# One-core attention and mixture kernel: q and k split as one 128-row tile, two heads per store, SyncE's transfers rearranged

**Profiler page.** How to read it: one execution, slowest core, us unless ns; L and a number is a source line. 1 busy time by engine, 2 the same in 40 slices (tenths; PEclk the granted TensorE clock), 3 DMA queues, 4 the chain that set the end, 5 groups by cost and what they waited for, 6 DMA issues and landing times.

```text
span 1338.7 us, 22129 instructions
## 1 busy us (share of the span) xinstructions
PE 1271.8 (95%) x7777; PEld 1144.4 (85%) x7777; DVE 651.9 (49%) x1258; ACT 560.6 (42%) x987; POOL 522.2 (39%) x373
## 2 busy tenths in 40 slices
PE   5999999999985699999999999998999999999998
PEld 4999999999852599898898989997998999999997
DVE  7999999999823311112121111214545445444443
ACT  3888888888853133333333333342221112111111
POOL 1777777777740243524434353454421101000000
PEclk9999999999988699999999999999999999999999
DMA  5434434443240232424333241445321102000000
GB/s 118 89 94 106 91 93 99 98 97 89 60 155 0 87 127 94 139 83 142 114 122 125 94 156 65 141 133 156 104 64 48 34 14 71 16 0 24 16 1 24
DMA packets 117483, 113.31 MB, mean 85 GB/s; under 512 B 74736, under 2 KB 84528, under 8 KB 117424
## 3 DMA queue, kind: packets, MB, share of 16 engines
q1 hardware_dynamic: 103552, 77.37, 21.1%
q0 software_dynamic: 6080, 19.93, 4.7%
q10 hardware_dynamic: 7792, 15.21, 3.1%
HBM read 81.90 MB, written 19.92 MB: 76 GB/s over the span
## 4 chain that ended last, share of the span: by engine, by line
PE 83%; DVE 8%; issue 3%; ACT 2%; POOL 2%; SPq 1%; DMA 1%; DVEq 0%; ACTq 0%
PE h_ps L650 32%; PE y_ps L669 11%; PE y_ps L667 11%; PE y_ps L668 10%; PE o_acc L533 4%; PE ring L494 3%; PE ring L507 3%; PE ring L495 2%; PE ring L508 2%; DVE k_parts L936 2%; PE t_ps L628 2%; DVE neg_max L906 1%; ACT probs L735 1%; PE logits_t_ps L575 1%; DVE q_lo L934 1%
## 5 line engine op out<-in xcount | busy, mean ns | idle before, releaser
L650 PE MATMUL h_ps<-x_hi,region_a 128*128 128x384 f32 (+1 forms) x1408 | 340.1, 314 | 2.9 <-DVE x_lo L1053 2.9
L1149 POOL TENSOR_TENSOR probs_lo<-probs,probs_hi 128x576 fp32r<-128x576 f32 x160 | 226.2, 1422 | 89.2 <-ACT probs_hi L743 89.0
L650 PEld LDWEIGHTS h_ps<-x_hi,region_a 128*128 128x128 f32 x1408 | 244.9, 189 | 8.9 <-DVE x_lo L1053 3.5
L650 PE MATMUL h_ps<-x_lo,region_a 128*128 128x384 f32 (+1 forms) x704 | 219.7, 312 | 0.0
L1063 DVE SCALAR_TENSOR_TENSOR h_lo<-h_ps,h_hi 128x256 fp32r<-128x256 f32 (+1 forms) x128 | 62.9, 491 | 319.0 <-ACT h_hi L829 297.4
L832 ACT ACTIVATE h_hi<-act_out 128x384 fp32r<-128x384 f32 (+1 forms) x112 | 53.7, 479 | 309.6 <-DVE act_out L1072 303.3
L667 PE MATMUL y_ps<-region_b,h_hi 128*128 128x512 f32 x448 | 176.0, 393 | 1.4 <-DVE h_lo L1078 1.4
L668 PE MATMUL y_ps<-region_b,h_hi 128*128 128x512 f32 x448 | 176.3, 394 | 0.0
L669 PE MATMUL y_ps<-region_b,h_lo 128*128 128x512 f32 x448 | 176.0, 393 | 0.0
L1135 POOL TENSOR_TENSOR region_b<-stage,region_b 128x1024 fp32r<-128x1024 f32 x40 | 95.8, 2395 | 168.4 <-ACT region_b L724 168.3
L829 ACT ACTIVATE h_hi<-h_ps 128x256 fp32r<-128x256 f32 (+1 forms) x128 | 56.0, 437 | 243.6 <-PE h_ps L650 232.1
(11 more groups left out here) (168 smaller groups left out, 2435.9 us busy)
## 6 DMA issues: line engine op xcount, KB each, us to landing
stage<-in_moe_w SPq DMA_DIRECT2D x56, 512.0 KB
expert_rows<-rows_out ACTq DMA_DIRECT2D x8, 768.0 KB, 3.8
q_hi<-q_hi SPq DMA_DIRECT2D x32, 160.0 KB
k_ones<-k_parts SPq DMA_DIRECT2D x32, 160.0 KB
qk_nat<-in_q SPq DMA_DIRECT2D x32, 128.0 KB, 2.7
qk_nat<-in_k SPq DMA_DIRECT2D x32, 128.0 KB, 2.7
v_nat<-in_v SPq DMA_DIRECT2D x16, 256.0 KB, 2.9
early<-in_moe_w SPq DMA_DIRECT2D x16, 256.0 KB, 3.1
```

Source lines behind the costliest of these rows:

```text
L650: mm = pe.matmul(h_ps[:, c % 2, 0:width], wt, x[kind][:, cc, :], start=(n == 0), stop=(n == 3 * C - 1))
L1149: pool.tensor_tensor(probs_lo[:, m % 4, :], probs[:, m % 4, :], probs_hi[:, m % 4, :].bitcast(F32), ALU.subtract).then_inc(lo_done, 1)
```

**Starting point.**

| what | before |
| --- | --- |
| time, median of 3 runs (lowest, highest) | 1343.21 us (1340.16, 1345.26) |
| time of the profiled execution | 1340.4 us |
| its span | 1338.7 us |
| busy over the span: PE, DVE, ACT, POOL | 1271.8, 651.9, 560.6, 522.2 us |
| busy in the stretch 162 to 224 us of attention, 62 us: PE, PEld, DVE, ACT, POOL | 60.44, 56.35, 57.44, 52.21, 46.94 us |
| granted TensorE clock in that stretch | 1.00 |
| DMA share and rate in it | 0.43, 101 GB/s |
| packets under 512 B, of all | 74736 of 117483 |

**Reference program.**

```python
# q, k, v: (4, 8, 576, 64); tau = 0.02
scores = scale * np.matmul(q, k.transpose(0, 1, 3, 2))
thresh = np.max(scores, axis=-1, keepdims=True) - tau
scores = np.where(scores >= thresh, scores, -1000000000.0)
scores = scores - np.max(scores, axis=-1, keepdims=True)
attn = np.exp(scores)
attn = attn / (np.sum(attn, axis=-1, keepdims=True) + 1e-09)
x = np.matmul(attn, v)            # 32 heads, each 576 x 64
x = x.transpose(0, 2, 1, 3).reshape(2304, 512)
x = moe(x)                        # 8 experts, 512 -> 1024 -> 512, top 2 of each row
out = moe2(x)                     # 512 -> 2048 -> 512
```

**Modification.** q and k are rounded in one ScalarE instruction over 128 partitions into `q_hi2`, and the rests are formed in one VectorE instruction into `k_parts`. Two transfers then bring k's rounded part and q's rest to `k_ones` and `q_lo`, and two later ones, two slots on, bring the copies that fill the other halves of `q_hi2` and `k_parts`. The rows of `q_lo` that were zeroed by a transfer for each head are now zeroed once, and the maxima use two other rows, so that the tile has 68 rows where it had 66 in the transposed product. Outputs are stored for two heads together, with 512 bytes in each run where there were 256, from the memory of `stage`. Loads of v and of the first expert's weights move to other slots.

```diff
         max_rest = sb("max_rest", [P, NT])
-        max_cols = sb("max_cols", [P, NT, D + 2], F32R)
+        max_cols = sb("max_cols", [P, NT, D + 4], F32R)
         ident_r = sb("ident_r", [P, P], F32R)
-        zero_rows = sb("zero_rows", [2, P])
         probs = sb("probs", [P, 4, S])
...
         rden = sb("rden", [P, NT])
-        x_head = sb("x_head", [P, 2, NT, D])
+        x_head = stage[:, :, :].rearrange("p r n -> p (r n)")[:, 0:4 * NT * D].rearrange("p (b t g d) -> p b t g d", b=2, t=NT, g=2)
         ring = ps("ring", [P, 3, 2, 512])
...
         v_in = [sem(f"v_in{i}") for i in range(2)]
-        qk_turned = sem("qk_turned"); q_hi_done = sem("q_hi_done"); k_hi_done = sem("k_hi_done")
+        qk_turned = sem("qk_turned"); qk_hi_done = sem("qk_hi_done")
+        parts_in = [sem(f"parts_in{i}") for i in range(2)]
         copies_in = [sem(f"copies_in{i}") for i in range(2)]
...
             return c // NT + 3 if c % NT == 1 else None
+        def copied_in(i, c):
+
+            return c // NT + 3 if c % NT == 3 else None
+
         def max_rows_in(i, c):
...
                 wait(sp, qk_turned, h0 - U + 2)
-                for src, col in ((qh, 0), (kh, D)):
-                    for g in range(2):
-                        sp.dma_start(qk_nat[:, pair, g, 0:FULL, col:col + D],
+                for g in range(2):
+                    for n, src in enumerate((qh, kh)):
+                        sp.dma_start(qk_nat[:, pair, g, 0:FULL, n * D:n * D + D],
                                      src[bass.ds(h0 + g, 1), 0:FULL * P, :].rearrange("h (p t) d -> p (h t) d", p=P)).then_inc(qk_in[pair], 16)
                 sp.wait_ge(padded, 1)
-                for src, col, at in ((qh, 0, 0), (kh, D, 0), (kh, D, TAIL)):
-                    sp.dma_start(qk_nat[at:at + TAIL, pair, :, FULL, col:col + D],
+                for n, src, at in ((0, qh, 0), (1, kh, 0), (1, kh, TAIL)):
+                    sp.dma_start(qk_nat[at:at + TAIL, pair, :, FULL, n * D:n * D + D],
                                  src[bass.ds(h0, 2), FULL * P:S, :].rearrange("h p d -> p h d")).then_inc(qk_in[pair], 16)
...
                 j = c % NT
+                if c in (0, 2 * NT) and has(i, 0, NH, U) and has(i, U, NH, U):
+                    load_pair(i, U if c == 0 else U + 2)
+                if c in (NT, 3 * NT) and has(i, 0, NH, U) and has(i, U, NH, U):
+                    load_v_pair(i, U if c == NT else U + 2)
+                if c == 3 * NT and has(i, 1, NCH, 1):
+                    wait(sp, first_w_lo, i * 2)
+                    sp.dma_start(first_layer_part(early, i + 1), w1[0].rearrange("(c p) f -> p c f", p=P)[:, :, span(i + 1, P)]).then_inc(first_w_in, 16)
+                    sp.dma_start(second_layer_part(early, i + 1), w2[0, span(i + 1, P), :]).then_inc(first_w_in, 16)
                 g = turned_in(i, c)
...
                     s = g % U
-                    wait(sp, k_hi_done, head(i, g) + 1)
-                    sp.dma_start(q_lo[D:D + 2, s, :].bitcast(F32).rearrange("p (t n) -> p t n", t=NT),
-                                 zero_rows[:, :].rearrange("p (o n) -> p o n", o=1).to_broadcast([2, NT, P])).then_inc(copies_in[g % 2], 16)
-                    sp.dma_start(q_hi2[D:P, s, :].bitcast(F32), q_hi2[0:D, s, :].bitcast(F32)).then_inc(copies_in[g % 2], 16)
-                    sp.dma_start(k_ones[0:D, s, :].bitcast(F32), k_parts[0:D, s, :].bitcast(F32)).then_inc(copies_in[g % 2], 16)
-                if c in (0, 2 * NT) and has(i, 0, NH, U) and has(i, U, NH, U):
-                    load_pair(i, U if c == 0 else U + 2)
-                if c in (3 * NT - 1, 4 * NT - 1) and has(i, 0, NH, U) and has(i, U, NH, U):
-                    load_v_pair(i, U if c == 3 * NT - 1 else U + 2)
+                    wait(sp, qk_hi_done, head(i, g) + 1)
+                    sp.dma_start(k_ones[0:D, s, :].bitcast(F32), q_hi2[D:P, s, :].bitcast(F32)).then_inc(parts_in[g % 2], 16)
+                    wait(sp, freed, past("qk", i, g))
+                    sp.dma_start(q_lo[0:D, s, :].bitcast(F32), k_parts[0:D, s, :].bitcast(F32)).then_inc(parts_in[g % 2], 16)
+                g = copied_in(i, c)
+                if g is not None and has(i, g, NH, U):
+                    s = g % U
+                    wait(sp, parts_in[s % 2], (head(i, g - s % 2) // 2 + 1) * 32)
+                    sp.dma_start(q_hi2[D:P, s, :].bitcast(F32), q_hi2[0:D, s, :].bitcast(F32)).then_inc(copies_in[s % 2], 16)
+                    sp.dma_start(k_parts[0:D, s, :].bitcast(F32), k_ones[0:D, s, :].bitcast(F32)).then_inc(copies_in[s % 2], 16)
                 if isinstance(i, int) and tile(i, c) == -6:
...
                     sp.dma_start(noise_sb[:, :, :], noise.rearrange("(t p) e -> p t e", p=P)).then_inc(route_in, 16)
-                if c == 1 and has(i, 0, NCH, 1):
-                    wait(sp, first_w_lo, i * 2)
-                    sp.dma_start(first_layer_part(early, i), w1[0].rearrange("(c p) f -> p c f", p=P)[:, :, span(i, P)]).then_inc(first_w_in, 16)
-                    sp.dma_start(second_layer_part(early, i), w2[0, span(i, P), :]).then_inc(first_w_in, 16)
-                if j == 4 and has(i, c // NT - 1, NH, U):
+                if c in (NT - 1, 3 * NT - 1) and has(i, c // NT - 1, NH, U):
                     h = c // NT - 1
                     wait(sp, freed, past("om", i, h + 2))
-                    g = head(i, h)
-                    b, hh = g // H, g % H
-                    dst = x_dram.rearrange("(b s) (h d) -> b h s d", b=B, h=H)[bass.ds(b, 1), bass.ds(hh, 1)]
+                    g = head(i, h - 1)
+                    b, hh = g // H, g % H // 2
+                    buf = (h - 1) % U // 2
+                    dst = x_dram.rearrange("(b s) (h d) -> b h s d", b=B, h=H // 2)[bass.ds(b, 1), bass.ds(hh, 1)]
                     sp.dma_start(dst[:, :, 0:FULL * P, :].rearrange("b h (p t) d -> p (b h t) d", p=P),
-                                 x_head[:, h % 2, 0:FULL, :]).then_inc(x_out[h % 2], 16)
+                                 x_head[:, buf, 0:FULL, :, :].rearrange("p t g d -> p t (g d)")).then_inc(x_out[buf], 16)
                     sp.dma_start(dst[:, :, FULL * P:S, :].rearrange("b h p d -> p (b h d)"),
-                                 x_head[0:TAIL, h % 2, FULL, :]).then_inc(x_out[h % 2], 16)
+                                 x_head[0:TAIL, buf, FULL, :, :].rearrange("p g d -> p (g d)")).then_inc(x_out[buf], 16)
             xr = x_dram.rearrange("(t p) d -> p t d", p=P)
...
                     if t == 0:
-                        wait(pe, copies_in[s % 2], (head(i, g - s % 2) // 2 + 1) * 48)
-                        wait(pe, freed, past("qk", i, g))
+                        wait(pe, copies_in[s % 2], (head(i, g - s % 2) // 2 + 1) * 32)
                     for a in range(2):
...
                         pe.matmul(dst, k_parts[:, s, cols], q_hi2[:, s, half], start=True, stop=False)
-                        mm = pe.matmul(dst, k_ones[0:D + 2, s, cols], q_lo[0:D + 2, s, half], start=False, stop=True)
+                        mm = pe.matmul(dst, k_ones[0:D + 4, s, cols], q_lo[0:D + 4, s, half], start=False, stop=True)
                     mm.then_inc(st_ready, 1)
...
                     for t in range(FULL):
-                        mm = pe.matmul(at[0:D + 2, 1, t * P:t * P + P], max_cols[:, t, :], ident_r[:, :], start=True, stop=True)
-                    mm = pe.matmul(at[0:D + 2, 0, MAX_TAIL:MAX_TAIL + TAIL], max_cols[:, FULL, :], ident_r[:, 0:TAIL], start=True, stop=True)
+                        mm = pe.matmul(at[0:D + 4, 1, t * P:t * P + P], max_cols[:, t, :], ident_r[:, :], start=True, stop=True)
+                    mm = pe.matmul(at[0:D + 4, 0, MAX_TAIL:MAX_TAIL + TAIL], max_cols[:, FULL, :], ident_r[:, 0:TAIL], start=True, stop=True)
                     mm.then_inc(max_turned, 1)
...
                     wait(act, st_ready, tile(i, (g - U) * NT + NT))
-                    flat = ring[:, place("qk", i, g)].rearrange("p a n -> p (a n)")
-                    act.activation(q_hi2[0:D, g % U, :], flat[0:D, 0:SP], ACT.Copy).then_inc(q_hi_done, 1)
-                    act.activation(k_parts[0:D, g % U, :], flat[D:P, 0:SP], ACT.Copy).then_inc(k_hi_done, 1)
+                    act.activation(q_hi2[:, g % U, :], ring[:, place("qk", i, g)].rearrange("p a n -> p (a n)")[:, 0:SP],
+                                   ACT.Copy).then_inc(qk_hi_done, 1)
                 if j == 4 and has(i, c // NT + 1, NH, U):
...
                     wait(act, max_turned, head(i, f) + 1)
-                    act.activation(q_lo[D:D + 2, f % U, 0:FULL * P], ring[D:D + 2, place("om", i, f), 1, :], ACT.Copy).then_inc(max_in, 1)
+                    act.activation(q_lo[D:D + 4, f % U, 0:FULL * P], ring[D:D + 4, place("om", i, f), 1, :], ACT.Copy).then_inc(max_in, 1)
             act.wait_ge(consts, 2)
...
             dve.memset(neg_max[:, :, :, :].bitcast(F32), 0.0)
-            dve.memset(zero_rows[:, :], 0.0)
-            dve.memset(max_cols[:, :, 0:D].bitcast(F32), 0.0)
```

(32 more changed lines are left out.)

**Outcome.** The kernel now needs 1.0% less time.

The changed kernel takes 1329.16 us, the median of 4 runs (1326.74 to 1329.52), where the kernel before took 1344.24 us over its 4 runs (1340.16 to 1346.64). The ratio is 0.9895, with a 95% interval of 0.9876 to 0.9913: 15.1 us or 1.05% faster.

What follows compares the result with a forecast made beforehand. TensorE was taken to bound attention. 1343.2 - 14.7 (buffer wait) - 2.3 (wait for the maximum) + 2 (start) = 1328; the prediction was 1329 us, range 1321 to 1341.

Steps and rivals of the forecast that it cites:

- its one large gap a head: TensorE in attention: next score product waits for the ring buffer VectorE frees last, 12.2 us over 22 heads.
- The gap is worth 0.46 us a head, 14.7 us: Score product's wait for turned q and k: buffer free about 0.8 us earlier, 0.46 us saved in all 32 heads.
- the wait for the maximum right behind it: TensorE's wait for VectorE's next maximum: 4.9 us over 22 heads, 0.22 each, a third counted, 2.3 us saved.
- The second hop lands in time in the loop: Attention loop: copies go out two slots after first parts, needed four slots later, so should land in time.
- The start costs 2 us, for the landing of the second hop: Kernel start: one more landing, 2.7 us by the q load, partly made up by the shorter split; 2 us charged.
- Fewer zero rows and larger stores relieve queues that end nothing: Transfer queues: fewer zero rows and small store packets relieve queues that end nothing; no gain in the sum.
- The way to the other side: SyncE's in-order queue: late copies make TensorE wait about 0.7 us a head, ending at 1350; chance of slower 0.10.

Runs made afterwards that it cites:

- the eased start: Changed kernel with q_lo cleared by GpSimd, and second pair's v and first expert weights loaded after head 2's copies: 1330.34 us, ratio to before 0.9905.

**Why the prediction was right, and which step of it was not.**

**The main cause of the gain is that q and k are split in one VectorE and one ScalarE instruction over 128 partitions.** With the split put back into two halves each, and everything else as changed, the kernel took 1351.19 us against 1329.16: 22.0 us. With the split alone undone, which also brings back the single hop of transfers, it took 1342.38 us, the time of the kernel before. Between those two kernels lie the 8.8 us that the second hop costs, and the change's gain is what is left: 22.0 - 8.8 = 13.2 us in these runs, 15.1 us against the four executions of the kernel before that were timed beside it.

Point by point:

- *TensorE bounds attention, and its one large gap a head stands where VectorE frees the buffer with turned q and k.* Right. Before, that score product started 0.59 us behind the matmul ahead of it, where neighbours stand 0.13 us apart; after, it starts 0.13 us behind, there is no such wait between 100 and 348 us, and the time per head went from 11.25 to 10.60 us.
- *The gap is worth 0.46 us a head, 14.7 us; the wait for the maximum right behind it a third of 0.22 us, 2.3 us.* The sum of 0.53 us a head was somewhat small (0.65 measured). Each wait also makes the matmul behind it about 0.1 us late, which the prediction left out: by TensorE's starts the first cost 0.54 us a head and the second 0.29, and both went in full; a new wait for GpSimd took 0.15 back. **The step that failed is the split into these two terms.** They are one chain: VectorE works in order, the subtraction stands ahead of the maximum of the next score tile, and TensorE needs both buffers. When 0.86 us of VectorE work was put behind the release, so that the buffer still came free early, the first wait stayed away and the second grew from 4.9 to 15.1 us over 22 heads; the kernel took 1344.64 us, so 15.5 of the 22.0 us were lost again. The early buffer with ScalarE's shorter copy is worth the other 6.5 us; these two weren't told apart. What brings most of the gain is 0.8 us less VectorE work ahead of that maximum. The same work in the head's last slot, again with a maximum behind it, cost 6.8 us (1335.92 us), so the load counts there too, and more than twice as much behind the split.
- *The second hop lands in time in the loop.* Right as far as waits go: from 100 to 348 us no engine waits for a transfer, though the transfers' share rose from 0.43 to 0.57. But it was put at nothing there, and with the split in halves two hops took 11.33 us a head where one took 11.23; what makes the 0.10 us stays open.
- *The start costs 2 us, for the landing of the second hop.* **This term was too small.** With the split in halves in both, two hops took 1351.19 us and one took 1342.38: 8.8 us, of which the traces have 3.0 before head 4. In the changed kernel's own trace head 4's first score product came 6.0 us later than in the kernel before: the first product of all 3.3 us later, behind 1.6 us more of clearing before the transposes (they started at 9.34 us) and a second landing; the rest by a wait of 3.6 us for head 2's copies. The granted clock was at half speed for some 7 us from 33 to 40 us, which cost about 2.4 us, an estimate from the spacing of the matmuls; yet from head 2 to head 4 both traces take 22.8 us. The mean clock differs between executions of one kernel, and the kernel with the split undone was 4.4 us late at head 4 in its trace and not at all in its median, so the 6.0 us of this pair of traces are likely more than the medians hold. Clearing on GpSimd and loading later brought head 4 forward by 2.6 us in its fastest execution and nothing in the median (1330.34 us).
- *Fewer zero rows and larger stores relieve queues that end nothing.* Right: packets under 512 bytes fell from 74736 to 56752, and with these parts alone the ratio to the kernel before was 0.9997, between 0.9985 and 1.0009.
- *The way to the other side, copies late behind waits in SyncE's queue.* Copies were late at the start alone (10.2 us in two waits over the first 40 us), and in the loop no engine waited for them.

That 1329 us met the measured 1329.16 so closely is luck. Two terms of the sum were too small and offset each other: the split brought 22.0 us where 17.0 were counted, and the second hop cost 8.8 us where 2 were charged.

**What to carry to other kernels.**

A wait names the instruction that came last, not what should be shortened: when two waits follow each other behind one in-order engine, count that engine's whole queue ahead of the second as one term, and do not price the waits apart. Halving the instructions by filling 128 partitions pays twice in such a place, since work behind the release is brought forward too. Two hops of transfers can land in time throughout a loop and still cost: compare a kernel with one hop and one with two, all else equal (8.8 us here), rather than look for a wait. At the start they cost their landings, where loads queued before them add to it. And compare the mean clock of two traces before reading a difference of a few us as the kernel's.

**What was not expected of the hardware.**

A VectorE subtraction of 64 x 640 with one operand in PSUM takes 0.82 us. Another with both operands in SBUF, added behind the split's in one kernel, took 0.81 us at 12.96 us, when GpSimd was idle, but 1.47 us on the mean of 21 from 100 to 348 us, and 1.81 at the longest. GpSimd's subtraction, which reads and writes SBUF, runs beside it and took 1.54 us on the mean where it takes 1.42 to 1.43 in the kernels before and after:

```profile
L947 DVE TENSOR_TENSOR spare<-stage 64x640 f32<-64x640 f32 x21 | 30.8, 1468 | 0.0
```

```profile
L1160 POOL TENSOR_TENSOR probs_lo<-probs,probs_hi 128x576 fp32r<-128x576 f32 x107 | 163.6, 1536 | 56.6 <-ACT probs_hi L754 56.6
```

In one head GpSimd's first of two began at 209.84 us and takes 1.43 us alone, so it would have ended about 211.27; the VectorE instruction, begun at 210.16, ended at 211.96, 0.69 us later, as if it had begun its work only then. The Trainium skill, page "SBUF — State Buffer", section "SBUF: two separate sides", says that the port pair shared by VectorE and GpSimd is held exclusively for a whole instruction, also against a VectorE operation with two SBUF inputs; these durations agree with it. Clearing of the same 640 columns reads nothing, took 0.59 us, and left GpSimd at 1.43 us.

TensorE's products of 288 columns start 0.24 us apart at the half clock and 0.13 us apart at the full one, so a clock that falls at the start costs nearly double the time of each of them. The fall came in some traces and not in others at the same place: the clock was at 1.00 throughout in the trace of the kernel before and in that of the eased start, which had a wait of 2.73 us there, and down in that of the changed kernel, after a wait of 3.62 us, and in that of the split undone, whose longest wait of TensorE there was 1.4 us. What decides it was not found, nor whether it belongs to the kernel at all: executions of the kernel before have mean clocks from 0.978 to 0.985.
